# The attention of both batches in one pipeline of eight head pairs, then the MLP of both

### What is the reference?

```python
# q, k, v: (2 batches, 8 heads, 1152, 64)
q_pool = q.reshape(B, H, S // 2, 2, D).mean(axis=3)            # 576 queries a head
scores = (q_pool @ k.transpose(0, 1, 3, 2)) / sqrt(D)
attn = softmax(scores); o = attn @ v                            # (2, 8, 576, 64)
x = o.transpose(0, 2, 1, 3).reshape(1152, 512)                  # heads side by side
y = softplus(x @ w_in) @ w_out                                  # 512 -> 2048 -> 512
yn = y / sqrt(mean(y * y) + 1e-6) * rms_g
out = (silu(yn @ w_gate) * (yn @ w_val)) @ w_out2               # 512 -> 1536 -> 512
```

### What was edited?

The eight pairs of both batches run as one loop, with one first pair; each batch has its own x tiles. The MLP of batch 0 and that of batch 1 follow. The last of the eight pairs is finished between whole first-layer blocks of batch 0's MLP: TensorE makes block 0, the last values, block 1, a spread of the reciprocals, block 2, the other spread, and then waits for both `normalise` steps before block 3. The high parts of the first four weight tiles are made by ScalarE in the last four slots of the last pair instead of in the first pair of a batch. The raw weights lie in the memory of raw k, so the first weight loads wait until the last pair's raw data is used, and some scratch lies in raw q. Between the two MLPs, TensorE's blocks wait for the copies of batch 0's output out of the accumulators (`o_gone`).

```diff
         o_t = sb("o_t", [P, Q])
-        xt_hi = sb("xt_hi", [P, NF, Q], F32R)
-        xt_lo = sb("xt_lo", [P, NF, Q], F32R)
-        w_raw = sb("w_raw", [P, WR, WT])
+        xt_hi = [sb(f"xt_hi{b}", [P, NF, Q], F32R) for b in range(B)]
+        xt_lo = [sb(f"xt_lo{b}", [P, NF, Q], F32R) for b in range(B)]
         w_hi = sb("w_hi", [P, WR, WT], F32R)
...
+
+        w_raw = k_raw[:, :, :].rearrange("p a c -> p (a c)")[:, 0:WR * WT].rearrange("p (s c) -> p s c", s=WR)
+        q_space = q_raw[:, :, :, :].rearrange("p a b c -> p (a b c)")
+
         ps = ctx.enter_context(nc.psum_tensor("ps", [P, 8 * BANK], F32))
...
         def scratch(i):
-            return prob[:, i * Q:(i + 1) * Q]
+            if i < 2 * NP:
+                return prob[:, i * Q:(i + 1) * Q]
+            return q_space[:, (i - 2 * NP) * Q:(i - 2 * NP + 1) * Q]
+
         log_b = [scratch(4 + i) for i in range(WR)]
         gate_b, val_b = [scratch(0), scratch(1)], [scratch(2), scratch(3)]
         y_raw, y_sq, y_sqsum, rms = scratch(6), scratch(7), scratch(8), scratch(4)
         rms_inv = scratch(9)
-        out_sb = prob[:, NP * S:NP * S + NF * Q].rearrange("p (f q) -> p f q", f=NF)
+        out_sb = prob[:, 0:NF * Q].rearrange("p (f q) -> p f q", f=NF)
...
         x_raw, x_hi_ok, x_done = ch("x_raw"), ch("x_hi_ok"), ch("x_done")
+        x_apart = x_raw.also()
         wraw_in = [ch(f"wraw_in{s}") for s in range(WR)]
...
             for b in range(B):
-                load_head(b, 0, 0)
-                load_head(b, 1, 1)
-                for n in range(WR):
-                    load_weight(n, n)
-                for i in range(1, H // 2):
+                for i in range(H // 2):
                     load_head(b, i * 2, 0)
                     load_head(b, i * 2 + 1, 1)
-                for i in range(1, NW // WR):
-                    for s in range(WR):
-                        load_weight(i * WR + s, s)
+            sp.wait_ge(raw_free.sem, raw_free.more())
+            for _ in range(B):
+                for n in range(NW):
+                    load_weight(n, n % WR)
...
             pool.sem_inc(v_free.sem, 2)
-            for _ in range(B):
-                for _ in range(H // 2):
-                    split_pair()
-                for n in range(NW):
-                    weight_lo(n % WR)
+            for _ in range(PAIRS):
+                split_pair()
+            for n in range(B * NW):
+                weight_lo(n % WR)
...
                     exponent(k)
-                    if prev is None and 0 <= k - 3 < WR:
-                        weight_hi(k - 3)
+                    if prev == PAIRS - 2 and 0 <= k - NK + WR:
+                        weight_hi(k - NK + WR)
                     if prev is not None and k in SLOT_SPREAD:
...
             act.sem_inc(y_done.sem, 1)
+            o_last = o_full.also()
             a.preload_act_table_set("natural_log_exp_and_others")
+            head_pair()
+            for i in range(1, PAIRS):
+                head_pair(i - 1)
+            a.preload_act_table_set("softplus")
+            side(0, 1)
+            transposed_hi(NK - 2)
+            widen()
+            side(1, 0)
+            transposed_hi(NK - 1)
+
             for b in range(B):
-                head_pair()
-                for i in range(1, H // 2):
-                    head_pair(i - 1)
-
-                a.preload_act_table_set("softplus")
-                side(0, 1)
-                transposed_hi(NK - 2)
-                widen()
-                side(1, 0)
-                transposed_hi(NK - 1)
-                side(1, 1)
-                for part in range(2):
-                    x_hi(NF - 1, part)
-
                 def up1(n, s):
...
                     up1(n, n % WR)
+                    if b == 0 and n == 0:
+                        side(1, 1)
+                    if b == 0 and n in (1, 2):
+                        x_hi(PAIRS - 1, n - 1)
                 act.wait_ge(log_free.sem, log_free.more(WR))
...
                 weight_hi(WR - 1)
-                a.preload_act_table_set("natural_log_exp_and_others")
                 for _ in range(N2 // WR - 1):
                     for s in range(WR):
                         act.wait_ge(w_free.sem, w_free.more())
                         weight_hi(s)
-                act.wait_ge(w_free.sem, w_free.more(WR - 1))
+                if b < B - 1:
+                    a.preload_act_table_set("softplus")
+                    for s in range(WR - 1):
+                        act.wait_ge(w_free.sem, w_free.more())
+                        weight_hi(s)
+                    act.wait_ge(o_last.sem, o_last.more(NF))
+                    weight_hi(WR - 1)
                 for f in range(NF):
                     act.wait_ge(o_sb.sem, o_sb.more())
-                    act.sem_inc(o_free.sem, 1)
                     act.dma_start(out[b * E + f * P:b * E + f * P + P, :], out_sb[:, f, :]).then_inc(stored.sem, 16)
...
             dve.sem_inc(const_pool.sem, 1)
-            dve.sem_inc(stored.sem, 16 * NF)
-            for _ in range(B):
-                head_pair()
-                for i in range(1, H // 2):
-                    head_pair(i - 1)
-                dve.wait_ge(stored.sem, stored.more(16 * NF))
-                fold(0, 1)
-                transposed_lo(NK - 2)
-                inverse(1)
-                fold(1, 0)
-                transposed_lo(NK - 1)
-                normalise(0)
-                fold(1, 1)
-                x_lo(NF - 1, 0)
-                normalise(1)
-                x_lo(NF - 1, 1)
-
+            head_pair()
+            for i in range(1, PAIRS):
+                head_pair(i - 1)
+            fold(0, 1)
+            transposed_lo(NK - 2)
+            inverse(1)
+            fold(1, 0)
+            transposed_lo(NK - 1)
+
+            for b in range(B):
                 def g_low(n, s):
...
                     g_low(n, n % WR)
+                    if b == 0 and n == 0:
+                        fold(1, 1)
+                    if b == 0 and n in (0, 1):
+                        normalise(n)
+                    if b == 0 and n in (1, 2):
+                        x_lo(PAIRS - 1, n - 1)
...
+                if b > 0:
+                    dve.wait_ge(stored.sem, stored.more(16 * NF))
                 dve.wait_ge(rms_ok.sem, rms_ok.more())
...
             pe.wait_ge(const_in.sem, const_in.more(16 + 1))
-            pe.sem_inc(o_free.sem, NF)
             keep_warm(WARM_UP)
-            for _ in range(B):
-                pe.wait_ge(o_free.sem, o_free.more(2))
-                pe.sem_inc(s_free.sem, 1)
-                head_pair(first=True)
-                for _ in range(1, H // 2):
-                    head_pair()
-
+            pe.sem_inc(s_free.sem, 1)
+            head_pair(first=True)
+            for _ in range(1, PAIRS):
+                head_pair()
+
+            for b in range(B):
                 def product(dst, slot, blocks, hi_of, lo_of, first, last, sem):
...
-                transposes(NK - 2)
-                pe.wait_ge(fold_ok.sem, fold_ok.more())
-                values(1, 0)
-                transposes(NK - 1)
-                pe.wait_ge(s_free.sem, s_free.more())
-                pe.wait_ge(w_ready.sem, w_ready.more())
-                up_part(0, early)
-                pe.wait_ge(fold_ok.sem, fold_ok.more(2))
-                pe.wait_ge(inv_ok.sem, inv_ok.more())
-                spread(0)
-                pe.wait_ge(t_free.sem, t_free.more(len(GROUPS)))
-                values(1, 1)
-                pe.wait_ge(w_ready.sem, w_ready.more())
-                up_part(1, early)
-                pe.wait_ge(fold_ok.sem, fold_ok.more())
-                spread(1)
-                pe.wait_ge(w_ready.sem, w_ready.more())
-                up_part(2, early)
-                pe.wait_ge(x_done.sem, x_done.more(2))
-                for n in range(WR - 1):
-                    product(pair(n), n, [(NF - 1, NF - 1)], x_of(xt_hi), x_of(xt_lo), False, True, h_full)
-
-                for n in range(WR - 1, N1):
+                if b == 0:
+
+                    transposes(NK - 2)
+                    pe.wait_ge(fold_ok.sem, fold_ok.more())
+                    values(1, 0)
+                    transposes(NK - 1)
+                    pe.wait_ge(s_free.sem, s_free.more())
                     pe.wait_ge(w_ready.sem, w_ready.more())
-                    if n >= WR:
-                        pe.wait_ge(g_raw.sem, g_raw.more())
+                    up(0, pair(0), h_full)
+                    pe.wait_ge(t_free.sem, t_free.more(len(GROUPS)))
+                    pe.wait_ge(fold_ok.sem, fold_ok.more())
+                    values(1, 1)
+                    pe.wait_ge(w_ready.sem, w_ready.more())
+                    up(1, pair(1), h_full)
+                    pe.wait_ge(fold_ok.sem, fold_ok.more())
+                    pe.wait_ge(inv_ok.sem, inv_ok.more())
+                    spread(0)
+                    pe.wait_ge(w_ready.sem, w_ready.more())
```

(42 more changed lines are left out.)

### Where does the old version spend its time?

How to read it: one execution, slowest core, us unless ns; L and a number is a source line. 1 busy time by engine, 2 the same in 40 slices (tenths; PEclk the granted TensorE clock), 3 DMA queues, 4 the chain that set the end, 5 groups by cost and what they waited for, 6 DMA issues and landing times.

```text
span 713.3 us, 12882 instructions
## 1 busy us (share of the span) xinstructions
PE 691.3 (97%) x5068; PEld 676.3 (95%) x5068; DVE 389.7 (55%) x569; ACT 372.1 (52%) x619; POOL 354.4 (50%) x372
## 2 busy tenths in 40 slices
PE   6989999999999999999999989999999999999998
PEld 6888999899999999999988989988999999999997
DVE  1889898744411274551079999995543023654401
ACT  1977888745532344433158868875654234434420
POOL 5787776034444444344687677740444342544441
PEclk9999999999999999999999999999999999999999
DMA  8337241113223223222917426020223322322221
GB/s 228 75 94 166 49 119 31 31 33 101 76 88 91 75 75 89 76 87 91 238 69 166 111 56 165 3 60 1 81 83 90 86 76 61 104 78 87 78 73 66
DMA packets 28508, 62.51 MB, mean 88 GB/s; under 512 B 3744, under 2 KB 3872, under 8 KB 28448
## 3 DMA queue, kind: packets, MB, share of 16 engines
q1 hardware_dynamic: 27008, 59.26, 30.4%
q10 hardware_dynamic: 1440, 2.43, 0.9%
HBM read 59.31 MB, written 2.36 MB: 86 GB/s over the span
## 4 chain that ended last, share of the span: by engine, by line
PE 84%; DVE 7%; POOL 3%; ACT 2%; DMA 1%; issue 1%; SPq 0%; POOLq 0%; DVEq 0%; ACTq 0%
PE ps L712 20%; PE ps L710 20%; PE ps L709 20%; PE ps L651 8%; PE ps L638 6%; PE ps L628 5%; PE ps L629 5%; DVE prob L458 3%; DVE big_lo L465 2%; DMA k_raw<-in_kT 1%; POOL kt L254 1%; DVE xt_lo L499 1%; ACT big_hi L319 1%; PE ps L661 1%; ACT prob L324 1%
## 5 line engine op out<-in xcount | busy, mean ns | idle before, releaser
L291 POOL TENSOR_TENSOR w_lo<-w_raw,w_hi 128x512 fp32r<-128x512 f32 x136 | 180.2, 1325 | 281.5 <-ACT w_hi L313 277.4
L709 PE MATMUL ps<-xt_hi,w_hi 128*128 128x288 f32 x640 | 178.5, 294 | 0.0
L710 PE MATMUL ps<-xt_lo,w_hi 128*128 128x288 f32 x640 | 178.0, 294 | 0.0
L712 PE MATMUL ps<-xt_hi,w_lo 128*128 128x288 f32 x640 | 137.0, 295 | 0.0
L313 ACT CAST w_hi<-w_raw 128x512 fp32r<-128x512 f32 x136 | 83.5, 614 | 84.9 <-PE ps L712 80.4
L710 PE MATMUL ps<-big_lo,w_hi 128*128 128x288 f32 x448 | 124.5, 294 | 0.0
L709 PE MATMUL ps<-big_hi,w_hi 128*128 128x288 f32 x448 | 124.3, 292 | 0.0
L709 PEld LDWEIGHTS ps<-xt_hi,w_hi 128*128 128x128 f32 x640 | 120.2, 188 | 0.2
L710 PEld LDWEIGHTS ps<-xt_lo,w_hi 128*128 128x128 f32 x640 | 120.2, 188 | 0.1
L458 DVE TENSOR_SCALAR_CACHE_REDUCE prob<-ps 128x1152 f32<-128x1152 f32 x72 | 97.5, 1355 | 30.9 <-PE ps L629 28.0
L324 ACT ACTIVATE prob<-prob,neg_max 128x1152 f32<-128x1152 f32 x72 | 91.0, 1263 | 28.2 <-DVE prob L458 28.0
(11 more groups left out here) (64 smaller groups left out, 906.4 us busy)
## 6 DMA issues: line engine op xcount, KB each, us to landing
w_raw<-in_w_stream SPq DMA_DIRECT2D x136, 256.0 KB, 2.6
k_raw<-in_kT SPq DMA_DIRECT2D x32, 288.0 KB, 5.1
q_raw<-in_qT SPq DMA_DIRECT2D x32, 288.0 KB, 6.5
v_raw<-in_v SPq DMA_DIRECT2D x16, 288.0 KB, 7.6
out_x<-prob ACTq DMA_DIRECT2D x8, 288.0 KB, 2.1
ident<-in_eye ACTq DMA_DIRECT2D x1, 64.0 KB, 1.8
gain<-in_rms_g ACTq DMA_DIRECT2D x1, 2.0 KB, 3.9
```

Of the source, the lines that this page charges most:

```text
L291: g.tensor_tensor(w_lo[:, s, :], w_raw[:, s, :], w_hi[:, s, :].bitcast(F32), ALU.subtract).then_inc(pool_self.sem, 1)
L709: mm(dst[:, half], wh, x_h[:, half], start=start, stop=False)
L710: mm(dst[:, half], wh, x_l[:, half], start=False, stop=False)
L712: done = mm(dst[:, half], wl, x_h[:, half], start=False, stop=stop)
```

### What were the times without the change?

| | before |
|---|---|
| median of 3 runs | 712.87 us (712.7 to 713.05) |
| the profiled execution | 715.09 us, span 713.3 us |
| mean granted TensorE clock | 0.995 |
| TensorE busy | 691.3 us, 97% of the span |
| VectorE, ScalarE, GpSimd busy | 389.7, 372.1, 354.4 us |
| shares of the chain that ended last | TensorE 84%, VectorE 7%, GpSimd 3%, ScalarE 2%, DMA 1% |
| high part of a weight tile, ScalarE (L313) | 614 ns each, 136 of them |
| VectorE's pass over a score tile (L458) | 1355 ns each, 72 of them |

### What was expected?

TensorE, busy for 97% of the span, was taken to bound the kernel nearly everywhere. A saving of 7.7 us less 1.3 us gave 6.4; 6.1 off the median made 706.8 us, between 704.5 and 710.3.

### Faster or slower?

Faster: a run takes 1.6% less time than it did.

The changed kernel takes 701.2 us (median of 4 runs, 701.0 to 703.08) against 712.92 us (4 runs, 712.7 to 713.05): a ratio of 0.9835, interval 0.9813 to 0.9857, 11.7 us faster. 706.8 us was forecast. The profiled execution took 701.0 us with a span of 699.2; that of before, 715.09, was itself 2.2 us over its kernel's median, so the two spans lie 14.1 us apart and not 11.7.

The account below looks back on a forecast made before the run.

Parts of the forecast that it names:

- the second filling and the second emptying of the attention pipeline: Batch 1's attention: the change takes no product away and can save only this filling and emptying, which batch 1 pays for.
- What falls away: Batch 1's attention: 132.9 us become four running rounds, 125.2 us, so 7.7 us fall away.
- 132.9 us of batch 1's attention: Before: 118.24 us from first score to last inverse step, 5.69, 5.18 and 3.30 us finishing, estimated 0.5 for the second spread.
- four rounds of 31.3: Batch 1's four pairs as further pipeline rounds, priced from two rounds in 62.6 us (416.26 to 478.86): 125.2 us.
- What comes back: Start of the first MLP: added costs of 0.6 us and 0.7 us, together 1.3 us.
- ScalarE's extra cast ahead of the last transposes: Last weight tile's high part (614 ns) on ScalarE before the casts the last transposes wait for: about 0.6 us.
- TensorE stood 0.67 us ahead of block 3: First MLP: TensorE waits before block 3 until the last normalise is through, estimated at 0.7 us.
- The change from one MLP to the other: Between the two MLPs: should cost nothing, since output copies and the next blocks' weights are ahead of TensorE.
- The sum is 7.7 - 1.3 = 6.4 us: Whole kernel: saving less added costs gives 6.4 us, of which 6.1 were taken off the median.
- The strongest way to the other side: Every merged round takes 34.0 us as VectorE falls behind: four are 136 us, kernel 717.3 us; slower given chance 0.05.

### Why was the prediction right in its direction and too small?

The main cause of the outcome is the one the prediction named: the second filling and the second emptying of the attention pipeline are gone. With the eight pairs in one pipeline and the last pair finished as before, the kernel took 704.39 us against 713.17: 8.8 of the 11.7 us (7.1 to 9.5 by the interval of that run). The other 3 us came with the new finish of the last pair, by a way that the prediction did not have: long rows of equal matmuls ran 1.3% faster.

*What falls away, forecast as 7.7 us (132.9 us of batch 1's attention for four rounds of 31.3).* The 132.9 us went, but the four rounds took 123.1 us, 30.8 each, so that the profiles show 9.8 us. The size of this term was off in the round: 31.3 came from the last two rounds of before, of 31.0 and 31.6, and the last holds a wait of TensorE of 0.75 us for VectorE's casts that none of the four rounds of after has. The same wait, 0.73 us, stands in the last round of batch 0:

```profile
126.59 1.41 PE L638 MATMUL ps<-ident,prob 128*128 128x128 f32 x9 [0.73 <-DVE big_lo L465]
...
475.60 1.41 PE L638 MATMUL ps<-ident,prob 128*128 128x128 f32 x9 [0.75 <-DVE big_lo L465]
```

So the last round of a batch was a dear one to take a price from: in all three traces of kernels with two pipelines it took 31.6 us in either batch, while none of the new pipeline's last four took more than 31.2.

Of the 9.8 us, 1.9 belong to the one profiled execution of before. In it TensorE stood 2.06 us in batch 1's second pair, and ran the next 3.4 us at a granted clock of 0.51, the lower level of 1.2 GHz. The row, and windows of TensorE in the same trace:

```profile
411.96 1.28 PE L638 MATMUL ps<-ident,prob 128*128 128x128 f32 x5 [2.06 <-DVE big_lo L465]
```

```profile
411.90:415.40 3.50, 3.44 (x16) 0.51 0.71 169
415.40:418.90 3.50, 3.50 (x26) 1.00 0.00 1
```

The kernel before with a short wait added in each MLP has the same attention and was profiled at a clock of 1.00 throughout; there TensorE stood 1.25 us at that place, and from the first score to the inverse step of the last pair went 116.3 us instead of 118.2 (its timeline, TensorE and VectorE):

```profile
360.87 0.34 PE L629 MATMUL ps<-kt,qt_hi 128*128 128x384 f32 x1
...
477.02 0.16 DVE L472 TENSOR_SCALAR row_tmp<-row_sum 128x5 f32<-128x5 f32 x1
```

The Trainium skill, page "TensorE: Matmul & The Clock Gate", section "What's actually happening", says that the clock is granted at one of two levels and changes between them; the trace agrees, with 0.51 and 1.00. Of the 1.9 us the wait itself is 0.8 us longer; no run here separates the effect of the clock in the rest. A third trace of the same attention, of the kernel before with eight small matmuls added in each MLP, has 114.8 us for this stretch (362.63 to 477.39), so that single executions scatter here by 3.5 us. By the 116.3 us this term is 7.9 us, by the 114.8 us 6.4. That 7.7 us were forecast is partly luck: the 118.24 us were high for the kernel before, and so was the price of a round, and the two cancel.

*What comes back, forecast as 1.3 us.* Right, with 1.2 us. ScalarE's extra cast ahead of the last transposes cost 0.5 us (a wait of 0.97 us where 0.47 stood) against an estimate of 0.6, and TensorE stood 0.67 us ahead of block 3 against 0.7. The change from one MLP to the other costs nothing, as said.

*"The sum is 7.7 - 1.3 = 6.4 us" (of which 6.1 were taken off, with no reason given).* This is the step that failed. It counts waits and work that the change moves and takes the MLP's long rows of matmuls as fixed. They are not. Before, the matmuls of 288 columns start 131.67 ns apart in the long rows of both MLPs; after, 130.0 ns apart from 277.6 to 594.5 us, 2,432 of them, an estimated 4.0 us less at the same granted clock. That the rhythm hangs on the order of work at the start of the MLP is shown: moving the three transposes of the second spread ahead of block 2 takes the kernel to 704.01 us and the step back to 131.67 ns, and so does the old finish, with 704.39. Each rests on one trace. That it is not the standstill ahead of block 3 is shown too: filled with small matmuls it leaves the short step as it is, and a standstill of 0.33 us at the same place in the kernel before brings no short step. Small matmuls ahead of block 3 do not bring it either in the old finish (706.63 us). Why one start falls into a rhythm of 780 ns for 6 matmuls and the other into one of 1,580 ns for 12 stays open, and so does whether every execution of a kernel takes the same one: of the changed kernel's four one took 703.08 us, 1.9 over the median, and of 13 of the kernel before one took 710.79 us, 2.4 under it, and neither has a trace.

Of the 14.1 us between the two profiled spans the parts are 9.8 for the attention of batch 1, 4.0 for the rhythm, 0.7 for the first four pairs (their last inverse step ends at 129.12 and not 129.86 us), less 1.2: 13.3 us. About 0.8 us is not accounted for. The 0.7 us were put at nothing in the prediction, and are uncertain themselves: in four other traces of the new pipeline this step ends between 128.93 and 129.51 us, in two others of the old one at 129.51 and 130.06. Against the medians, with 7.9 us in place of the 9.8, the parts come to 11.4 of the 11.7 us.

*The strongest way to the other side* (every further round takes 34.0 us because VectorE falls behind) did not come: the rounds of the long pipeline got no slower from pair to pair; the last was 30.55 us.

### What carries over to other kernels?

Where a pipeline is filled and emptied once for each of several equal batches, joining them is worth the emptying plus what the filling costs over a running round; take the price of a round from the middle of a batch and not from its last one, and look whether the one profiled execution has a long wait or a slow stretch of clock in the part that you subtract. When a kernel's time is mostly long rows of equal matmuls, count the matmuls in equal windows before and after: a difference of 1% in the count, with no idle time and the same granted clock, came here to a third of the whole gain, and no wait shows it. Such a part of a gain can hang on small matters of order and be lost with the next edit: here three transposes moved by one block cost 2.8 us.

### What did the runs show of the hardware?

- Rows of equal matmuls (fp32r, 128 rows and columns of weights, 288 moving columns, a weight load for each) ran at two steps, 130.0 and 131.67 ns, at a granted clock of 1.00. A rhythm once taken held for hundreds of microseconds, over the change from one MLP to the other and over four plain matmuls of 288 columns at 371.8 us. In the two kernels that had the short one it ended at the same matmul of the program, the 68th behind the four plain ones of the second batch's MLP, at 594.5 and 596.0 us, with one step of 156 and 155 ns; at the same place of the first batch's MLP it went on. No unbroken row was seen to turn from the long one to the short one.
- The Trainium skill, page "TensorE: Matmul & The Clock Gate", section "Wait — 56ns, not 53.3ns?", gives the start-to-start time of back-to-back matmuls at the upper clock as the columns over 2.4 GHz and about 2.5 ns more, from rows with other column counts. Worked out from it as an estimate, 288 columns would be 122.5 ns; the runs here show 130.0 and 131.67 ns, and for these rows the measurement decides.
- A plain f32 matmul of 128 columns ran as two records 112 ns apart: eight of them cost 1.8 us.
